# Banded attention: another order of VectorE's work within a round

## What was changed

In each round VectorE takes the reciprocal of step w+1 first, then, in one round of four, the output copy, and then bias and maximum of step w+2. The turned copy comes after them.

```diff
                 for w in range(UB):
                     m, i = w // QT, w % QT
+                    if w + 1 < UB:
+                        inverse(w + 1)
+                    if w >= 5 and w % 4 == 1:
+                        out_odd(w // 2 - 1)
                     if w + 2 < UB:
                         bias_max(w + 2)
-                    if w + 1 < UB:
-                        inverse(w + 1)
                     if w >= 1 and w - 1 not in COPY_ACT:
                         copy_turned(w - 1)
-                    if w >= 5 and w % 4 == 1:
-                        out_odd(w // 2 - 1)
```

## The computation

```python
scores = scale * np.matmul(q, k.transpose(0, 1, 3, 2))      # 2 x 8 heads, 768 x 768, head size 64
keep = is_global | is_local
scores = np.where(keep, scores - slopes * dist, -1e9)
a = np.exp(scores - np.max(scores, axis=-1, keepdims=True))
a = a / (np.sum(a, axis=-1, keepdims=True) + 1e-09)
attn_out = np.matmul(a, v)
...
```

## Where the time went without the edit

| | |
|---|---|
| time, median of 3 runs | 784.19 us (783.99 to 786.34) |
| the profiled execution | 783.9 us, its span 782.0 us |
| PE busy | 758.8 us (97%) |
| DVE busy | 375.7 us (48%) |
| ACT busy | 324.1 us (41%) |
| POOL busy | 205.7 us (26%) |

### Profiler output for the unedited kernel

The page is one execution under the profiler, slowest core; times in us unless marked ns, Lnnn a source line. Parts: engine busy times, 40 slices in busy tenths (PEclk is TensorE's granted clock), DMA queues, the critical chain, the costliest instruction groups (busy, mean ns, idle before and its releaser), DMA issues.

```text
span 782.0 us, 11550 instructions
## 1 busy us (share of the span) xinstructions
PE 758.8 (97%) x4218; PEld 613.9 (79%) x4218; DVE 375.7 (48%) x851; ACT 324.1 (41%) x637; POOL 205.7 (26%) x267
## 2 busy tenths in 40 slices
PE   7999999999999999999999999999999999999994
PEld 5666557887878887788888887798898989898883
DVE  5777866542625235343245662545253455454331
ACT  5788864333242223341135541444242444443321
POOL 5478830000000400003200234332243422242421
PEclk9999999999999999999999999999999999999998
DMA  8768405400010000100333365446164374655221
GB/s 187 209 170 273 116 3 164 152 10 1 1 54 1 2 0 1 54 1 0 108 106 126 93 178 106 121 116 180 23 188 107 99 196 125 162 158 140 46 51 23
DMA packets 76380, 75.30 MB, mean 96 GB/s; under 512 B 46302, under 2 KB 53982, under 8 KB 76320
## 3 DMA queue, kind: packets, MB, share of 16 engines
q1 hardware_dynamic: 68272, 61.64, 26.6%
q0 software_dynamic: 7760, 12.89, 8.8%
q10 hardware_dynamic: 288, 0.00, 0.0%
HBM read 62.32 MB, written 13.75 MB: 97 GB/s over the span
## 4 chain that ended last, share of the span: by engine, by line
PE 87%; DVE 5%; DMA 2%; SPq 2%; issue 1%; ACT 1%; POOL 1%; DVEq 0%; ACTq 0%
PE banks L513 26%; PE banks L544 13%; PE banks L1047 11%; PE banks L1068 10%; PE banks L1110 8%; PE banks L1076 4%; PE banks L1089 4%; PE banks L1722 2%; PE banks L1702 2%; PE banks L1687 1%; SPq L1530 1%; PE banks L1037 1%; DMA rawv<-in_v_dram 1%; DMA rawk<-in_k_dram 1%; PE banks L1668 1%
## 5 line engine op out<-in xcount | busy, mean ns | idle before, releaser
L513 PE MATMUL banks<-XN,W_mid 128*128 128x512 f32 x552 | 134.5, 396 | 0.0
L513 PEld LDWEIGHTS banks<-XN,W_mid 128*128 128x128 f32 x552 | 103.5, 188 | 25.5 <-issue 1.0
L406 POOL DMA_INDIRECT slots<-entry,slot_x x24 | 23.9, 996 | 268.3 <-DVE slot_x L835 261.9
L1068 PE MATMUL banks<-W_mid,XN 128*128 128x512 f32 x240 | 72.2, 399 | 0.0
L513 PE MATMUL banks<-XN,W 128*128 128x512 f32 x288 | 70.5, 397 | 0.0
L513 PEld LDWEIGHTS banks<-XN,W 128*128 128x128 f32 x288 | 53.4, 188 | 14.4 <-issue 2.0
L650 ACT ACTIVATE HT<-act_b 128x512 fp32r<-128x512 f32 x36 | 22.8, 634 | 94.4 <-DVE act_b L756 86.3
L1110 PE MATMUL banks<-W_mid,XN 128*128 128x512 f32 x180 | 56.5, 406 | 0.0
L1606 POOL TENSOR_TENSOR prob<-prob,rinv 128x512 f32<-128x512 f32 (+1 forms) x47 | 47.5, 1010 | 32.5 <-DVE rinv L1909 32.3
L754 DVE TENSOR_TENSOR act_b<-act_b,banks 128x512 f32<-128x512 f32 x36 | 24.7, 686 | 64.5 <-ACT act_b L643 61.4
L934 POOL DMA_INDIRECT out_dram<-xT x16 | 25.5, 1596 | 102.0 <-DVE xT L1249 83.1
(11 more groups left out here) (228 smaller groups left out, 1417.6 us busy)
## 6 DMA issues: line engine op xcount, KB each, us to landing
stage<-in_moe_w_dram SPq DMA_DIRECT2D x64, 512.0 KB, 3.9
rawv<-in_v_dram SPq DMA_DIRECT2D x16, 192.0 KB, 3.3
out_dram<-zrow SPq DMA_DIRECT2D x1, 3072.0 KB, 12.8
moe_rows<-xT SPq DMA_DIRECT2D x12, 256.0 KB, 2.5
rawq<-in_q_dram SPq DMA_DIRECT2D x14, 192.0 KB, 3.2
rawk<-in_k_dram SPq DMA_DIRECT2D x14, 192.0 KB, 3.8
stage<-in_moe_w_gate_dram SPq DMA_DIRECT2D x4, 512.0 KB, 3.6
stage<-in_moe_w_val_dram SPq DMA_DIRECT2D x4, 512.0 KB, 3.8
```

The lines of the kernel that those rows point to most:

```text
L513: last = nc.tensor.matmul(bank[2 * kind + n % 2][:], up_weight(kind, hw, k, c), xn[:, hx, k, :], start=(m == 0 and k == 0), stop=(m == 2 a ...
L1068: last = nc.tensor.matmul(bank[5 + t][:], he_pair[:, k, hh, t * P:(t + 1) * P], w2_part(e, hw, k), start=(q == 1), stop=(q == 24))
```

## Timing with the edit

Change in run time: +0.68%.

The changed kernel took 790.25 us (median of 6, 789.19 to 792.61) against 784.38 us for the kernel before in the same series (median of 6, 782.81 to 786.34): a ratio of 1.0068, 95% interval 1.0048 to 1.0089, slower by 5.9 us (0.7%). The profiled execution after took 792.61 us, the longest of the six.

What follows compares the result with a forecast made beforehand. The prediction took attention's rounds, about 2 us each, to be held by hand-overs between engines, none full. It summed 4.6 us lost and about 0.8 us won to +3.8 us: 788.0 us, between 781.0 and 793.5.

Steps and rivals of the forecast that it cites:

- its sum: Over attention's rounds: 4.6 us lost and about 0.8 us won, +3.8 us for the kernel.
- VectorE can no longer run ahead of ScalarE: In attention's rounds: bias and maximum start about 0.9 us later, behind the reciprocal, which needs the step before's exponentials.
- The ring: In attention: maximum, exponentials and reciprocal in turn, 0.43 + 1.01 + 0.37 us plus about 0.15 us of hand-overs, 1.96 us.
- a round loses 0.1 us, 4.6 us in 46 rounds: In attention: other ScalarE or VectorE work can lengthen a round and is not made up; estimated 0.1 us over 46 rounds.
- 0.8 us is won back: In attention: about 0.8 us won where TensorE waited for normalised probabilities or the output copy.
- The turned copy follows the later maximum: In attention's rounds: the copy of the turned probabilities also comes after the later maximum; no size of its own given.
- The output copy inside the ring: In attention's rounds on VectorE: named among other work that can lengthen a round; no size of its own given.

## Review

### Why the prediction was right, and where its sum was short

The main cause of the slowdown (784.38 to 790.25 us, 0.7%): with the reciprocal of step w+1 ahead, the bias and maximum of step w+2, which need only their scores, wait on VectorE for the exponentials of w+1. VectorE's wait for exponentials in attention rose from 1.2 to 22.9 us, and ScalarE's wait for the maximum from 4.6 to 12.0 us. With the changed order kept and this wait removed (the reciprocal taken of the previous step's sums) the loss was gone: ratio to the kernel before 0.9991 (0.9978 to 1.0004). With the old order and only this wait added, 0.35% of loss came (0.20 to 0.49%), about half. The kernel without the wait also spares GpSimd its wait for a reciprocal of fresh sums, so it does not prove by itself that all of the loss is VectorE's wait.

- *VectorE can no longer run ahead of ScalarE, and maximum, exponentials and reciprocal form a ring.* Right. The reciprocal ahead alone, with the output copy left last, gave a ratio of 1.0055 (1.0040 to 1.0071), most of the whole change's 1.0068. Before, the maximum of a step began ahead of the end of the exponentials of the step before it in 23 of 35 rounds (steps 13 to 47); in the changed kernel in none. The Trainium skill, "TensorE: Matmul & The Clock Gate", section "Architectural detail: the array is 16× 32×32, not 1× 128×128", says that VectorE and ScalarE take their instructions in strict order. The traces agree: VectorE stood for 22.9 us ahead of the reciprocal while its wait for the scores of the maximum behind it, 16.9 us before, went from the list.
- *The ring takes 1.96 us, a round's length, and with the other work of both engines in it a round loses 0.1 us, 4.6 us in 46 rounds.* The mechanism was right and the size near: from step 12 to step 47, at full clock in both profiled executions, a round took 0.11 us more (74.6 to 78.5 us in 35 rounds, by the starts of the reciprocals). But the 0.1 us was not added up from anything, so that it came close is in part luck. The prediction named an output copy inside the ring and ScalarE's other work, without a price for either, and they do not weigh alike. The nine rounds with VectorE's output copy in them lost 0.23 us each (2.12 to 2.35 us on average), together 2.1 of the 3.9 us; the other 26 lost 0.07 us each. ScalarE's other work (weight pieces, turned copies, queries) shows less: the 12 rounds in which the exponentials began over 0.2 us after their first maximum was ready went from 2.41 to 2.50 us, the other 23 from 1.99 to 2.11.
- *0.8 us is won back where TensorE waited for normalised probabilities and the output copy.* This is the term of the sum that failed. The waits shrank, from 4.9 to 1.9 us and from 4.4 to 1.5 us of weight-load waits, but no gain is to be seen: the values then waited for VectorE's turned copy, 9.8 us at weight loads and 7.3 us at products against 5.7 and 0.7 (a load and its product can wait at the same time, so the two do not add up). A wait that goes is no gain when the engine is held in the next place. Without this term the sum is 4.6 us; 5.9 us was measured, with a 95% interval from about 3.8 to 7.0 us, and the rest of the difference lies within it.
- *The turned copy follows the later maximum.* It does, but no loss could be traced to it: with the turned copy moved to the front TensorE's weight loads waited 0.3 us for it in place of 9.8, and the kernel was as slow, ratio 1.0060 (1.0038 to 1.0082). ScalarE waited even longer for the maximum there (16.7 us against 12.0), which could hide a gain.
- *The output copy inside the ring is one of the things that can lengthen a round.* It does, but it has a second cost that the prediction did not see. Put ahead of the maximum alone, with no reciprocal ahead, it cost as much as the whole change: 1.0061 (1.0041 to 1.0080), because it waits for the values of step w-2 (9.7 us in ten rounds, none before) and holds up the maximum, the reciprocal and the normalisation behind it. In the changed kernel that wait is 0.6 us, since VectorE already comes late. The two losses do not add up: each alone is 0.5 to 0.6%, both together 0.7%. Left last in its round with the reciprocal ahead, the copy costs in another place: the nine rounds took 2.17 us, but TensorE's weight loads waited 7.0 us for it in place of 1.5. What it adds to the whole time on top of the reciprocal is within the intervals and stays open.

The busy shares gave no hint. The Trainium skill, "Perfetto Trace Analysis", section "Identifying the Most-Contended Engine", advises to find the most-contended engine by its occupancy, and warns that the busy share of TensorE's matmuls is not a good measure of how close a kernel is to its limit. This case agrees as far as it goes: TensorE shows 97% before and 96% after, and the loss lies in waits between VectorE and ScalarE, each under half busy over the span.

### What to carry to other kernels

On an engine that runs in order, a short operation that needs the newest result of another engine, put ahead of a long one that needs only old results, takes away the lead of the engine that runs it: two engines that worked side by side then take turns, and other work of either can lengthen the round. Before moving an instruction up, ask when its input is ready compared with the input of what it overtakes; if it is later, the move can be paid round after round, here 0.11 us of about 2.1. An idle engine downstream (GpSimd waiting 26.9 us for the reciprocal) is no reason for such a move by itself: its wait rose to 34.5 us.

### What the runs showed of the hardware

TensorE's mean granted clock differs between executions of the same kernel: from 0.990 to 0.996 in the series of the kernel with the turned copy in front. The profiled executions show where it is lost. In the one of the changed kernel the granted clock went from full (2.4 GHz) to half (1.2 GHz) at about 13 us and was full again from 20 us. Windows of that execution (stretch, busy us by engine, clock, DMA share, GB/s):

```profile
10.00:12.00 2.00, 1.14 (x6) 0.50 (x6) 1.39 (x11) 1.98 (x8) 0.90 (x2) 1.00 1.12 254
12.00:14.00 2.00, 0.86 (x5) 0.49 (x6) 1.26 (x8) 1.43 (x5) 1.20 (x2) 0.72 1.18 267
14.00:16.00 2.00, 2.00 (x9) 1.67 (x10) 0.52 (x3) 1.25 (x5) 0.60 (x1) 0.50 1.19 268
16.00:18.00 2.00, 2.00 (x12) 1.02 (x9) 1.56 (x7) 0.15 (x2) 1.04 (x1) 0.50 0.76 170
18.00:20.00 2.00, 2.00 (x11) 1.21 (x11) 0.50 (x3) 1.78 (x6) 0.32 (x1) 0.58 0.42 127
```

TensorE had been partly idle just before (1.14 and 0.86 of 2 us busy). In the profiled execution of the kernel with nothing but one wait added it was no busier in the same two stretches (0.98 and 0.86 us), and the clock stayed full there; it fell at about 39 us instead. Why it falls in one execution and not in the other is not shown. The two stretches of that kernel:

```profile
10.00:12.00 2.00, 0.98 (x6) 0.50 (x6) 1.42 (x9) 2.00 (x10) 0.61 (x1) 1.00 1.03 235
12.00:14.00 2.00, 0.86 (x6) 0.30 (x4) 1.39 (x9) 1.56 (x6) 1.04 (x1) 1.00 1.15 260
```

The clock is not the cause of the difference between the kernels: five executions of the changed kernel with a mean clock of 0.995 to 0.996 took 789.19 to 790.63 us, and the profiled one of the kernel before, at 0.997, took 783.9 us. In the series of the kernel with the turned copy in front, executions with a mean clock of 0.996 to 0.997 took 787.45 and 787.73 us against 782.80, 782.93 and 784.26 us of the kernel before, about 4.3 us apart. But the clock goes with a part of each kernel's spread: in that series the executions at 0.990 to 0.993 took 3.4 us longer on average than those at 0.995 to 0.997 with the turned copy in front, and 1.6 us longer with the kernel before, up to about half of what was to be measured.
